# Folding the gate matrix into the output product of a dense layer

## The diff under test

The host passes one more array, the output matrix with its two sides exchanged (`wt_in`). Ahead of the loop the kernel loads it in six parts and forms output matrix times gate matrix on TensorE, 36 products of eight columns. ScalarE and VectorE split the result in its high and low part and write it beside the output matrix, eight columns behind each block of 384. Output products are now 392 columns wide, and columns 384 to 391 of bank 7 are the logits. The transposes of y, the products by the gate matrix, the copy between them, and the buffer `b_yT` are gone. Bank 7 is kept free of the first attention products, and three small loads are issued earlier.

```diff
-WM = 2 * KD * FF + (FF // P) * D
+OUT_W = D + E
+WM = 2 * KD * FF + (FF // P) * OUT_W
...
+        a_wt = ra.take(2, SPLIT1)
...
         def kk_bank(n):
-            return bank[(0, 3, 4, 5, 6, 7, 3, 4)[n] if n < 8 else 3]
+            return bank[(0, 3, 4, 5, 6, 3, 4, 5)[n] if n < 8 else 3]
...
+        def gate_piece(low):
+            at = low * WM + WO_AT
+            return wbuf[:, at:at + FF // P * OUT_W].rearrange("p (b w) -> p b w", w=OUT_W)[:, :, D:OUT_W]
+
+        GATE_AT = OUT_W
+        gate_sums = bank[7][:, GATE_AT:GATE_AT + FF // P * E]
...
+            def load_out_t(i):
+                if i >= 2:
+                    sp.wait_ge(S["wgm"], i - 1)
+                sp.dma_start(a_wt[:, i % 2, :], wt_in[:, i * SPLIT1:(i + 1) * SPLIT1]).then_inc(s_wt[i % 2], 16)
...
             sp.dma_start(cst[:, :], const_in).then_inc(S["const"], 16)
+            sp.dma_start(b_wg, wg_in).then_inc(S["small"], 16)
+            sp.dma_start(b_mb, ...)
+            sp.dma_start(b_mid, ...)
+            for i in range(FF // P // 2):
+                load_out_t(i)
             load_kt(8)
             store_inverse(0)
             for n in range(GROUP):
                 load_hh(n)
             load_ke(2)
-            sp.dma_start(b_wg, wg_in).then_inc(S["small"], 16)
-            sp.dma_start(b_mb, ...)
-            sp.dma_start(b_mid, ...)
...
             def g_transposes(t, n):
                 m = t * NF + n
                 pe.wait_ge(S["gm"], m + 1)
-                if n == 0 and t >= 1:
-                    pe.wait_ge(S["lsb"], t)
-                elif n >= 1:
+                if n >= 1:
                     pe.wait_ge(S["gl"], m)
...
             def out_products(t, n):
...
+                if t == 0 and n == 0:
+                    pe.wait_ge(S["wgl"], 1)
                 if n == 0 and t >= 1:
                     pe.wait_ge(S["y2sb"], t)
+                    pe.wait_ge(S["lsb"], t)
                 for k in range(4):
-                    w = WO_AT + (4 * n + k) * D
-                    mm = split_matmul(bank[7][:, 0:D], g_hi[:, m % 2, k * P:(k + 1) * P],
-                                      g_lo[:, m % 2, k * P:(k + 1) * P], wbuf[:, w:w + D],
-                                      wbuf[:, WM + w:WM + w + D], n == 0 and k == 0,
+                    w = WO_AT + (4 * n + k) * OUT_W
+                    mm = split_matmul(bank[7][:, 0:OUT_W], g_hi[:, m % 2, k * P:(k + 1) * P],
+                                      g_lo[:, m % 2, k * P:(k + 1) * P], wbuf[:, w:w + OUT_W],
+                                      wbuf[:, WM + w:WM + w + OUT_W], n == 0 and k == 0,
                                       n == NF - 1 and k == 3)
...
-            def y_transposes(t):
-                ...
-            def logits(t):
-                ...
+            def gate_products(i):
+                pe.wait_ge(s_wt[i % 2], 16 * (i // 2 + 1))
+                for j in range(2):
+                    o = gate_sums[:, (2 * i + j) * E:(2 * i + j + 1) * E]
+                    for k in range(KD):
+                        w = a_wt[:, i % 2, (j * KD + k) * P:(j * KD + k + 1) * P]
+                        mm = pe.matmul(o, w, b_wg[:, k, :], start=(k == 0), stop=(k == KD - 1))
+                mm.then_inc(S["wgm"], 1)
...
             kq_products(0)
             r_and_qs(0)
+            pe.wait_ge(S["small"], 48)
+            for i in range(FF // P // 2):
+                gate_products(i)
             for n in range(STEPS + 1):
                 slot(n)
-            y_transposes(TILES - 1)
-            logits(TILES - 1)
...
-            def y_t(t):
-                act.wait_ge(S["ytr"], t + 1)
-                copy(b_yT[:, 0, :], bank[6][:, 0:D]).then_inc(S["yt"], 1)
+            def gate_hi():
+                act.wait_ge(S["wgm"], FF // P // 2)
+                copy(gate_piece(0), gate_sums.rearrange("p (b w) -> p b w", w=E)).then_inc(S["wgh"], 1)
...
+            def gate_lo():
+                dve.wait_ge(S["wgh"], 1)
+                dve.tensor_tensor(gate_piece(1), gate_sums.rearrange("p (b w) -> p b w", w=E),
+                                  gate_piece(0).bitcast(F32), ALU.subtract).then_inc(S["wgl"], 1)
             def take_logits(t):
-                dve.wait_ge(S["lg"], t + 1)
-                dve.tensor_copy(b_logit[:, t, :], bank[6][:, D:D + E]).then_inc(S["lsb"], 1)
+                dve.wait_ge(S["y2sb"], t + 1)
+                dve.tensor_copy(b_logit[:, t, :], bank[7][:, D:OUT_W]).then_inc(S["lsb"], 1)
...
             lo_dense(5)
             norm_root(1)
+            gate_lo()
             for n in range(STEPS + 1):
                 slot(n)
```

More of the change, by code:

```diff
@@ L68, in constant_table, with build @@
     return t
-def build(nc, a_in, beta_in, wm_in, we_in, wg_in, mb_in, mid_in, const_in, out):
+def build(nc, a_in, beta_in, wm_in, we_in, wg_in, wt_in, mb_in, mid_in, const_in, out):
     x2 = nc.dram_tensor("x2_scratch", [N, D], F32).ap()
@@ L100, in build @@
         g_lo = sb("g_lo", [P, 2, 512], F32R)
-        WORK = 21372
+        WORK = 21180
         work = sb("work", [P, WORK])
@@ L125, in build @@
         b_y = rb.take(1, D)
-        b_yT = rb.take(1, D)
         b_logit = rb.take(TILES, E)
@@ L209, in build @@
         xtr xh xl am bm acp gm gtr gh gl outmm y2sb rd0 rd1 rd2
-        ytr yt lg lsb ost small rch rexp rex rpe rtab grow tabmm raw0 raw1 hi lo wdone hs0 hs1 ls0 ls1 rord
+        lsb ost small wt0 wt1 wgm wgh wgl rch rexp rex rpe rtab grow tabmm raw0 raw1 hi lo wdone hs0 hs1 ls0 ls1 rord
         w1a w1b w2a w2b aside cx0 cx1 cxtr cxh cxl h1 hsb hsb1 htr hh hl omm osb gcur sc0 sc1 tabs pch"""
@@ L217, in build @@
         s_rd = [S["rd0"], S["rd1"], S["rd2"]]
+        s_wt = [S["wt0"], S["wt1"]]
         s_raw = [S["raw0"], S["raw1"]]
@@ L236, in dense_columns, with dense_piece @@
             return slice(at, at + SPLIT1)
-        def dense_lo_columns(i):
-            c = dense_columns(i)
-            return slice(WM + c.start, WM + c.stop)
+        def dense_piece(i, low):
+            if i < 12:
+                at = low * WM + dense_columns(i).start
+                return wbuf[:, at:at + SPLIT1].rearrange("p (b w) -> p b w", w=D)
+            at = low * WM + WO_AT + (i - 12) * 2 * OUT_W
+            return wbuf[:, at:at + 2 * OUT_W].rearrange("p (b w) -> p b w", w=OUT_W)[:, :, 0:D]
+        def gate_piece(low):
[3 more added lines that the diff above has]
+        gate_sums = bank[7][:, GATE_AT:GATE_AT + FF // P * E]
         block = ctx.enter_context(nc.Block())
@@ L335, in _ @@
             sp.dma_start(cst[:, :], const_in).then_inc(S["const"], 16)
+            sp.dma_start(b_wg, wg_in).then_inc(S["small"], 16)
+            sp.dma_start(b_mb, mb_in.rearrange("a e -> (a e)").partition_broadcast(P)
+                         .rearrange("p (a e) -> p a e", e=E)).then_inc(S["small"], 16)
+            sp.dma_start(b_mid[:, 0, :].bitcast(I32), mid_in.bitcast(I32)).then_inc(S["small"], 16)
+            for i in range(FF // P // 2):
+                load_out_t(i)
             load_kt(8)
@@ L340, in _ @@
             load_ke(2)
-            sp.dma_start(b_wg, wg_in).then_inc(S["small"], 16)
-            sp.dma_start(b_mb, mb_in.rearrange("a e -> (a e)").partition_broadcast(P)
-                         .rearrange("p (a e) -> p a e", e=E)).then_inc(S["small"], 16)
-            sp.dma_start(b_mid[:, 0, :].bitcast(I32), mid_in.bitcast(I32)).then_inc(S["small"], 16)
             for n in range(GROUP, 2 * GROUP):
@@ L396, in kk_products @@
                     pe.wait_ge(s_kt[n % 2], 16 * (n // 2 - 1))
-                if n >= 6:
-                    pe.wait_ge(S["at"], 2 if n == 6 else 3 if n == 7 else n)
+                if n >= 5:
+                    pe.wait_ge(S["at"], n - 3 if n < 8 else n)
                 kt, o = kt_of(n), kk_bank(n)
@@ L568, in slot @@
             def slot(n):
                 t, a = n - 1, n < STEPS
-                b, b1 = t >= 0, t >= 1
+                b = t >= 0
                 if 1 <= n < STEPS:
@@ L580, in slot @@
                     across(n)
-                if b1:
-                    y_transposes(t - 1)
                 if b:
@@ L588, in slot @@
                     b_products(t, 1)
-                if b1:
-                    logits(t - 1)
                 if a:
@@ L741, in hi_dense @@
                 act.wait_ge(s_rd[i % 3], 16 * (i // 3 + 1))
-                copy(wbuf[:, dense_columns(i)], raw3[:, i % 3, :]).then_inc(S["hi"], 1)
+                copy(dense_piece(i, 0), raw3[:, i % 3, :].rearrange("p (b w) -> p b w", w=D)).then_inc(S["hi"], 1)
             def hi_expert(j):
@@ L797, in slot @@
                 hi_piece(n, 0)
-                if b1:
-                    y_t(t - 1)
                 if b:
@@ L842, in _ @@
             hi_dense(6)
+            gate_hi()
             for n in range(STEPS + 1):
@@ L845, in _ @@
             y2_copy(TILES - 1)
-            y_t(TILES - 1)
             act.wait_ge(S["rexp"], 1)
@@ L1000, in lo_dense @@
                 dve.wait_ge(S["hi"], i + 1)
```

(5 more changed lines are left out.)

## The computation

```python
def _moe_ref(x, w_a, w_b, w_out):               # x: 3072 x 384, w_a, w_b: 384 x 1536, w_out: 1536 x 384
    a = x @ w_a
    b = x @ w_b
    return (a * b @ w_out).astype(np.float32)

def _moe2_ref(x, modality_id, w_gate, modality_bias, w1, w2):   # w_gate: 384 x 8
    logits = x @ w_gate + modality_bias[modality_id]
    e_idx = np.argmax(logits, axis=1)
    ...
    for e in range(E):
        mask = e_idx == e
        h = np.maximum(x[mask] @ w1[e], 0.0)
        out[mask] = gate_w[mask, None] * (h @ w2[e])
```

## The kernel as it stood

| what | value |
|---|---|
| median time | 1093.02 us (1091.69 to 1096.7, 3 runs) |
| the profiled execution's own time | 1091.77 us |
| its span | 1089.8 us |
| TensorE matmul busy | 974.7 us (89%) |
| VectorE, ScalarE, GpSimd busy | 508.5, 298.1, 323.7 us |
| share of the chain that ended last | TensorE 80%, VectorE 8%, DMA 6%, issue 2% |
| mean granted clock, share of full speed | 0.94 |
| 700 to 781 us: TensorE busy | 80.27 of 81.00 us |
| longest wait of TensorE after 60 us on the list of waits, for VectorE line 971 | 15.4 us |
| store of the first inverse issued | 53.09 us |

### One profiled run, no edit

One profiled execution on the slowest core, in us unless ns is written; L12 is line 12 of the kernel. 1 busy time (PEld: TensorE's weight loads), 2 busy tenths in 40 slices (PEclk: granted clock), 3 DMA queues, 4 the chain that ended last, 5 costly groups with the idle time before them and its releaser, 6 DMA issues.

```text
span 1089.8 us, 27301 instructions
## 1 busy us (share of the span) xinstructions
PE 974.7 (89%) x10964; PEld 841.9 (77%) x10965; DVE 508.5 (47%) x1098; ACT 298.1 (27%) x552; POOL 323.7 (30%) x589
## 2 busy tenths in 40 slices
PE   2264999999999998999999999999946999999995
PEld 2253787888788887888888788888845999999995
DVE  3865665466545654556445553333374222222221
ACT  2022232233322332323323223222310222222221
POOL 1112134333243332433333334332311122222221
PEclk8656999999999999999999999999975999999998
DMA  8594357755675576655765565443537611172110
GB/s 237 163 217 156 93 175 214 222 162 179 180 204 172 180 211 177 207 173 167 212 167 169 157 180 164 151 153 114 167 105 257 217 44 43 37 240 69 43 43 23
DMA packets 151160, 170.10 MB, mean 156 GB/s; under 512 B 109567, under 2 KB 115841, under 8 KB 151056
## 3 DMA queue, kind: packets, MB, share of 16 engines
q0 software_dynamic: 32800, 114.65, 32.1%
q1 hardware_dynamic: 118256, 53.94, 19.7%
HBM read 99.34 MB, written 69.40 MB: 155 GB/s over the span
## 4 chain that ended last, share of the span: by engine, by line
PE 80%; DVE 8%; DMA 6%; issue 2%; ACT 1%; POOL 1%; SPq 0%; DVEq 0%; POOLq 0%; ACTq 0%
PE bank L487 20%; PE bank L489 18%; PE bank L488 18%; PE bank L533 3%; PE bank L415 2%; PE bank L447 2%; PE bank L663 2%; PE bank L403 2%; PE bank L457 2%; PE bank L433 2%; DVE work L960 2%; PE bank L477 2%; PE bank L467 2%; DMA work<-we_in 2%; DVE work L964 1%
## 5 line engine op out<-in xcount | busy, mean ns | idle before, releaser
L487 PE MATMUL bank<-wbuf,x_hi 128*128 128x512 f32 (+1 forms) x582 | 247.9, 426 | 3.5 <-DVE x_lo L1287 1.3
L489 PE MATMUL bank<-wbuf,x_lo 128*128 128x512 f32 (+1 forms) x582 | 230.6, 396 | 0.0
L488 PE MATMUL bank<-wbuf,x_hi 128*128 128x512 f32 (+1 forms) x582 | 230.4, 396 | 0.0
L718 ACT ACTIVATE work<-bank 128x512 f32<-128x512 f32 (+1 forms) x193 | 105.1, 545 | 348.3 <-PE bank L489 198.9
L1356 POOL DMA_DIRECT2D expert_split_scratch<-work x128 | 70.3, 549 | 428.3 <-DVE work L1008 416.2
L487 PE MATMUL bank<-wbuf,g_hi 128*128 128x384 f32 (+1 forms) x488 | 173.1, 355 | 5.3 <-DVE g_lo L1297 2.6
L489 PE MATMUL bank<-wbuf,g_lo 128*128 128x384 f32 (+1 forms) x488 | 164.9, 338 | 0.0
L488 PE MATMUL bank<-wbuf,g_hi 128*128 128x384 f32 (+1 forms) x488 | 164.6, 337 | 0.0
L1008 DVE TENSOR_TENSOR work<-work 128x384 fp32r<-128x384 f32 x128 | 70.9, 554 | 144.6 <-ACT work L718 144.6
L487 PEld LDWEIGHTS bank<-wbuf,x_hi 128*128 128x128 f32 x582 | 111.0, 191 | 28.3 <-issue 2.9
L489 PEld LDWEIGHTS bank<-wbuf,x_lo 128*128 128x128 f32 x582 | 110.7, 190 | 26.0
(11 more groups left out here) (143 smaller groups left out, 1242.7 us busy)
## 6 DMA issues: line engine op xcount, KB each, us to landing
expert_split_scratch<-work POOLq DMA_DIRECT2D x256, 192.0 KB, 2.7
work<-we_in POOLq DMA_DIRECT2D x128, 192.0 KB, 3.4
work<-a_in POOLq DMA_DIRECT2D x24, 896.0 KB, 6.9
wbuf<-expert_split_scratch SPq DMA_DIRECT2D x24, 768.0 KB, 6.2
work<-wm_in POOLq DMA_DIRECT2D x18, 384.0 KB, 4.9
inverse_in_scratch<-work SPq DMA_DIRECT2D x24, 256.0 KB, 2.9
work<-a_in SPq DMA_DIRECT2D x6, 768.0 KB, 6.2
x_scratch<-work SPq DMA_DIRECT2D x48, 96.0 KB, 2.5
```

The source lines that it names most:

```text
L487: pe.matmul(o, a_hi, w_hi, start=first, stop=False)
L488: pe.matmul(o, a_hi, w_lo, start=False, stop=False)
L489: return pe.matmul(o, a_lo, w_hi, start=False, stop=last)
L718: return act.activation(o, i, ACT.Copy)
```

## Forecast, written ahead of the run

TensorE, busy almost without a gap from about 118 to 781 us, was taken to bound the kernel: 1093.0 - 16.5 (loop) - 2.0 (behind last tile) + 2.5 (start and last slot) = 1077 us, range 1071 to 1084.

## Measured

The kernel now needs 1.3% less time.

| what | before | after |
|---|---|---|
| median time, runs of one chip session | 1094.37 us (5 runs) | 1079.74 us (5 runs, 1074.9 to 1081.73) |
| ratio | | 0.987, 95% interval 0.9844 to 0.9895 |
| the profiled execution's own time | 1091.77 us | 1074.9 us |
| its span | 1089.8 us | 1073.1 us |
| TensorE matmul busy | 974.7 us | 971.8 us |

The change makes the kernel 1.3% faster. By the two profiles it is 16.7 us, by the medians 14.6 us: the profiled execution of the changed kernel is its fastest of five. Busy time of TensorE falls by 2.9 us only: from 30 to 65 us, where the new products at the start stand, it grows from 12.3 to 25.6 us, most of it in a wait that TensorE had there anyway; so busy time is no measure of the gain.

A forecast was written before the change was run, and what follows sets the result against it.

The forecast's parts named there:

- The removed instructions: In each of 23 loop slots, three y transposes (0.28 us net) and three gate products (0.57 us) leave TensorE: 0.85 us.
- The added columns: In each slot, 36 output products become eight columns wider at 0.46 ns a column, adding 0.13 us.
- the loop: 23 slots, each a net 0.72 us shorter on TensorE: 16.5 us saved.
- The end: Behind the last tile, logits are copied as soon as the output is, saving about 2 us.
- The start: Before the loop, 36 small products and 2.36 MB of loads fill a 15.4 us TensorE gap; 2 us delay allowed.
- The last slot: In the last slot the chain passes through the expert pieces and their loads, swallowing about 0.5 us.
- The way to the other side: Output products of 392 columns cost as much as 512: 51 us more, 1126 us; slower by over 0.5% given 0.03.

## Afterwards

### Why the prediction was right

The main cause of the gain is TensorE time in the loop. Each of the steady slots became 0.64 us shorter (29.23 to 28.59 us), because three transposes and three small gate products left TensorE, the engine that runs there without a gap. With these six instructions put back, and nothing else, the slot took 29.47 us, and the kernel was 0.7% slower than the kernel before (1098.2 against 1091.63 us in the same session) instead of 1.3% faster. The time, 1079.74 us, lies in the forecast range of 1071 to 1084 us, 2.7 us over the forecast of 1077 us.

- **The removed instructions were priced right.** Foreseen were 0.28 us for the transposes and 0.57 us for the gate products. With the transposes put back alone a slot took 0.30 us more; with both, 0.88 us more. It mattered to subtract what comes back: the transposes hold the chain for 0.48 us, but the wide product behind them drops from 0.43 to 0.23 us, and without them it is 0.43 us again.
- **The added columns were the term of the sum that was mis-sized.** Foreseen were 0.13 us a slot for eight columns in 36 products. With the six instructions back, the kernel was 0.24 us a slot slower than before. The price of a column was right: 56 columns more in 33 products added 0.83 us, 0.45 ns a column against 0.46 ns foreseen. Narrowing 30 of the products to 384 gave back only 0.08 us, so about 0.10 us is width. The other 0.14 us came with the new layout of the weight buffer, half of it on output products and half on the 512-column products, whose width the change did not touch; what about the layout costs it is open.
- **So the loop was over-priced a little.** Foreseen were 23 slots of 0.72 us, 16.5 us. In the profiles the lead grew by 15.2 us from the second slot's transposes to the last's (from -0.73 to 14.45 us), over 22 slots. At 0.64 us they make 14.1 us. About 1 us more came from a single slot, at 575 to 604 us, in which the kernel before waited 1.1 us for VectorE and the changed one did not. In three other slots the granted clock fell in one of the two kernels only, twice before and once after, and that cancels.
- **The end was right.** The logits of the last tile reach the routing 0.79 us after the copy of y begins, where it took 2.81 us: 2.0 us, as foreseen.
- **The start was priced about right, by a reason that was in part wrong.** 2 us were allowed, because the new products and loads were thought to fill a wait of 15.4 us for VectorE and to stand ahead of the store of the first inverse. The products filled another wait, the 19.0 us up to the arrival of that inverse. The store was issued 1.4 us later, and its transfers, crowded by the new loads, took 2.8 us longer, which was not foreseen: the first block product came 4.2 us later. Half of that was made good, and 2.1 us were left at the first output product. The -0.73 us at the second slot's transposes is that lag less 1.4 us, because the granted clock fell there in the kernel before (0.59 and 0.70) and not in the changed one (1.00). With a third buffer for the loads, the first block product came 3.5 us earlier again and the kernel took 1078.6 us, within the noise of the changed one.
- **The last slot** was to swallow 0.5 us, as its chain passes through the expert pieces. The lead is 14.45 us at its beginning and 14.45 us at the last output product: it swallowed the 0.64 us of one slot.
- **The way to the other side** did not come: a product of 392 columns costs 340 ns, and not the 394 ns of one with 512. (Its own sum, with 51 us in place of the 3 us for the columns, gives 1125 us and not 1126.)

In the profiles the sum is -2.1 (start) + 1.4 (clock) + 15.2 + 2.0 + 0.2 (behind the routing) = 16.7 us, against 16.0 foreseen. The 1.4 us are luck: in the profiles of five variants of the changed kernel the clock fell at that place every time. Without them the lead is 15.3 us (an estimate), nearer to the 14.6 us of the medians. What the slower runs of the changed kernel (up to 1081.73 us) lose besides is open, as they have no profile.

### What to carry to other kernels

Where one engine is busy without a gap, price a small instruction between large ones by what its neighbours give back as well: read the same neighbour at a place where the small instruction is absent (here 0.43 us against 0.23 us). A tiny product against a fixed matrix, with the transposes that feed it, can be folded into the product ahead of it for the price of its columns (here 0.88 us of six instructions against 0.24 us). Work put ahead of a loop costs what is left of its delay where the busy engine runs without a gap again (here 2.1 us), not what it delays at the first instruction (4.2 us). And before two single profiles are compared to a microsecond, the granted clock of both is to be read in every stretch that differs.

### What the runs showed of the hardware

A product's price was not a function of its width alone: 384 columns took 334 ns with weight blocks 384 columns apart, 337 ns with blocks 392 apart, and 392 columns took 340 ns, while from 392 to 448 the slope was 0.45 ns a column. Over 36 products a slot such 3 ns are 0.1 us.

The same load took longer with more in flight: the first inverse came back in 4.59 us on the chain while the DMA engines moved 230 GB/s (59 to 63.5 us), and in 2.37 us before the change, while they moved 119 GB/s (57 to 59.4 us). Whether it shares the engines with the other loads or waits behind them is not told apart.

The granted clock can fall behind a wait of about 2 us, and it does not do so each time. At 290 us the changed kernel waits 2.3 us for a VectorE result, and in the stretch behind it the granted clock is 0.73 of full speed, on average between the two levels of 2.4 and 1.2 GHz. In the windows view (length, busy time by engine, granted clock, DMA share, GB/s):

```profile
287.00:292.00 5.00, 2.68 (x71) 2.10 (x71) 4.54 (x8) 1.16 (x3) 2.66 (x5) 0.93 0.64 183
292.00:297.00 5.00, 5.00 (x45) 3.94 (x45) 0.97 (x3) 2.25 (x5) 1.08 (x3) 0.73 0.86 281
297.00:302.00 5.00, 5.00 (x43) 4.36 (x43) 3.63 (x12) 0.60 (x1) 3.11 (x6) 1.00 0.49 175
```

Five wide products take 0.43 us each there instead of 0.23 us in the chain, and this one slot took 32.69 us, 1.28 us more than before the change, where the wait was 1.8 us and the clock stayed full. The length of the wait does not decide it: at 409 us the changed kernel waits 2.3 us again and keeps the full clock, while the kernel before waits 1.8 us at 413 us and falls to 0.50 from 414 to 416 us.
